# Twenty-two turns of the identity on TensorE before the first tile's turns

## What was changed

Between the wait for the identity and the wait for the attention, TensorE now waits for `att` to reach 11 and then transposes the identity 22 times into the first 128 columns of `acc_main[1]`. Nothing reads these results. The six turns of the tile and all that follows are as before.

```diff
+WARM_FROM = 11
+WARM_TURNS = 22
...
             pe.wait_ge(id_ready, 1)
+            pe.wait_ge(att, WARM_FROM)
+            for _ in range(WARM_TURNS):
+                nc.tensor.transpose(acc_main[1][:, 0:P], identity[:, :], identity[:, :])
             pe.wait_ge(att, ATT_OPS - 1)
             turn_whole(x_block, 0, x_turned, (att, ATT_OPS))
             phase(0, 0, 0, 1, 1, None, x_turns(1, 0), 0)
```

## The computation

```python
w = softmax(weight_gen)                      # over the 7 taps, per token and head
x = einsum('bshk,bskhg->bshg', w, x_unf)     # each token: itself and the 6 before it
h = x @ w_in1                                # 8192 x 192 @ 192 x 2048
g = where(h > 0, h, exp(min(h, 0)) - 1)
y = g @ w_out1                               # 2048 x 192
h = y @ w_in2
g = h * clip(h + 3, 0, 6) / 6
out = g @ w_out2
```

## Where the time went without the edit

| | |
|---|---|
| time, median of 3 runs | 1188.24 us |
| time of the profiled execution | 1188.7 us |
| its span | 1187.2 us |
| mean granted TensorE clock | 0.998 |
| TensorE matmul busy | 1159.1 us (98%) |
| TensorE weight load busy | 1057.6 us (89%) |
| DVE busy | 855.0 us (72%) |
| ACT busy | 751.4 us (63%) |
| GpSimd busy | 728.1 us (61%) |
| share of TensorE in the chain that ended last | 93% |

### One profiled run, no edit

The page is one execution under the profiler, slowest core; times in us unless marked ns, Lnnn a source line. Parts: engine busy times, 40 slices in busy tenths (PEclk is TensorE's granted clock), DMA queues, the critical chain, the costliest instruction groups (busy, mean ns, idle before and its releaser), DMA issues.

```text
span 1187.2 us, 27425 instructions
## 1 busy us (share of the span) xinstructions
PE 1159.1 (98%) x10080; PEld 1057.6 (89%) x10080; DVE 855.0 (72%) x1200; ACT 751.4 (63%) x1298; POOL 728.1 (61%) x554
## 2 busy tenths in 40 slices
PE   3999999999999999999999999999999999999998
PEld 2876899999998889999988898889999899988996
DVE  5779587795868868587795868868687795876442
ACT  4876666656566575666666656575665666666564
POOL 5879656565655656556565655656556565565563
PEclk9999999999999999999999999999999999999999
DMA  7311001000010000000010000000001010000000
GB/s 197 101 50 50 3 18 35 17 34 0 17 33 17 33 0 20 30 17 33 0 50 0 17 33 17 33 0 17 33 17 33 0 50 0 13 0 14 2 1 28
DMA packets 15694, 31.60 MB, mean 27 GB/s; under 512 B 1462, under 2 KB 9780, under 8 KB 15664
## 3 DMA queue, kind: packets, MB, share of 16 engines
q1 hardware_dynamic: 15664, 31.19, 8.2%
HBM read 24.89 MB, written 6.29 MB: 26 GB/s over the span
## 4 chain that ended last, share of the span: by engine, by line
PE 93%; DVE 3%; POOL 2%; ACT 1%; DMA 1%; issue 0%; SPq 0%; DVEq 0%; ACTq 0%
PE h L357 23%; PE h L374 20%; PE acc L406 16%; PE acc L416 13%; PE acc L387 10%; PE acc L396 9%; POOL g_lo L1071 1%; DMA x_tile<-in_x 1%; PE acc L456 1%; DVE tap L898 1%; PE acc L460 1%; DVE g_full L914 0%; DVE pre L905 0%; ACT g_hi L650 0%; DVE h L869 0%
## 5 line engine op out<-in xcount | busy, mean ns | idle before, releaser
L1071 POOL TENSOR_TENSOR g_lo<-g_full,g_hi 128x512 fp32r<-128x512 f32 x511 | 685.4, 1342 | 443.7 <-ACT g_hi L650 442.9
L650 ACT ACTIVATE g_hi<-g_full 128x512 fp32r<-128x512 f32 x512 | 322.6, 630 | 108.6 <-PE acc L416 99.7
L918 DVE SCALAR_TENSOR_TENSOR g_full<-pre,h 128x512 f32<-128x512 f32 x256 | 174.0, 680 | 138.5 <-ACT pre L637 138.4
L905 DVE TENSOR_SCALAR pre<-h 128x512 f32<-128x512 f32 x240 | 165.6, 690 | 142.0 <-PE h L374 141.0
L634 ACT ACTIVATE pre<-pre 128x512 f32<-128x512 f32 x240 | 151.9, 633 | 168.5 <-DVE pre L905 166.8
L637 ACT ACTIVATE pre<-h 128x512 f32<-128x512 f32 x256 | 153.4, 599 | 128.9 <-PE h L374 125.4
L357 PE MATMUL h<-feed_hi,in_lo 64*128 64x512 f32 x512 | 204.5, 399 | 2.3 <-DVE g_full L914 1.5
L374 PE MATMUL h<-feed_hi,in_lo 64*128 64x512 f32 x512 | 203.9, 398 | 0.0
L387 PE MATMUL acc<-g_lo,out_tail 64*128 64x512 f32 x508 | 199.8, 393 | 2.2 <-POOL g_lo L1071 2.2
L374 PE MATMUL h<-feed_tail,in_tail_hi 64*128 64x512 f32 x512 | 201.7, 394 | 0.0
L396 PE MATMUL acc<-g_lo,out_tail 64*128 64x512 f32 x508 | 201.6, 397 | 0.0
(11 more groups left out here) (123 smaller groups left out, 3275.4 us busy)
## 6 DMA issues: line engine op xcount, KB each, us to landing
x_tile<-in_x SPq DMA_DIRECT2D x14, 960.0 KB
result<-o_tile SPq DMA_DIRECT2D x16, 384.0 KB, 2.3
stage_out<-in_moe_w_out SPq DMA_DIRECT2D x8, 384.0 KB, 3.8
stage_in<-in_moe_w_in SPq DMA_DIRECT2D x8, 256.0 KB, 3.0
gen<-in_weight_gen SPq DMA_DIRECT2D x16, 112.0 KB, 2.3
stage_tail<-in_moe_w_in SPq DMA_DIRECT2D x16, 64.0 KB, 2.9
stage_tail<-in_moe_w_in SPq DMA_DIRECT2D x8, 128.0 KB, 3.4
x_tile<-in_x SPq DMA_DIRECT2D x1, 768.0 KB
```

Source lines behind the costliest of these rows:

```text
L650: nc.scalar.activation(g_hi[:, f % RING, :], g_full[:, f % RING, :], ACT.Copy).then_inc(hi_ready, 1)
L905: nc.vector.tensor_scalar(pre[:, f % RING, :], h_bank[f % RING][:, :], 0.0, None, ALU.min).then_inc(min_ready, 1)
L918: nc.vector.scalar_tensor_tensor(out=g_full[:, slot, :], in0=pre[:, slot, :], scalar=1.0, in1=h_bank[slot][:, :], op0=ALU.min, op1=ALU.mul ...
L1071: nc.gpsimd.tensor_tensor(g_lo[:, slot, :], g_full[:, slot, :], g_hi[:, slot, :].bitcast(F32), ALU.subtract).then_inc(lo_ready, 1)
```

## Timing with the edit

The kernel needs nearly the same time, 0.12% less.

| | before | after |
|---|---|---|
| median of 22 runs each | 1188.64 us | 1187.53 us |
| lowest to highest | 1188.15 to 1189.51 | 1185.36 to 1188.29 |
| ratio, 95% interval | | 0.9988 (0.9982 to 0.9993) |
| profiled execution, its span | 1188.7, 1187.2 us | 1186.35, 1184.8 us |

The change gains 1.1 us. The runs of the kernel after spread over 2.9 us, those of before over 1.4 us.

A forecast was written before the change was run, and what follows sets the result against it. TensorE was taken to bound the kernel, with 93% of the last-ending chain. A held clock would gain 0.7 + 2.0 - 0.1 = 2.6 us, a fallen one 0.5 to 1; likeliest 1.8, so 1186.4 us, range 1184.4 to 1188.8.

The forecast's parts named there:

- The range and the side: Whole kernel: 1184.4 to 1188.8 us; chances 0.38 faster by over 0.2%, 0.57 within 0.2%, 0.05 slower by over 0.2%.
- The slow pace as a cold clock: TensorE's first products: a matmul every 0.42 us or so per side means 1.2 GHz after idleness, though records say 1.00.
- What 22 turns take: Added turns on idle TensorE from 12:61 at the earliest: 0.22 us each, 4.84 us together, delaying real turns at most 0.15.
- The full gain: First tile, clock staying up: 0.7 us on its turns plus 2.0 up to the first h, less 0.1, gives 2.6.
- the two cases: Between turns and feed_lo: clock holds, gain 2.6 us, or falls again, 0.5 to 1 us left; likeliest between, 1.8.
- ACT and GpSimd as idle before the first h: First tile: both engines idle before the first h and follow it, so most of the 2.6 us passes to the end.
- The strongest way to the other side: Later busy stretch: one more at half clock costs 1.7 us; with no gain at the start, 1190 us; slower chance 0.05.

## Review

### Why the prediction came out as it did

**The cause, outright.** The change gained 1.1 us (1187.53 against 1188.64, ratio 0.9988) because TensorE was already at 2.4 GHz when the first tile's turns and products came. With one turn of the identity in place of 22, at the same place and behind the same wait, no gain was seen: the trace decides it, with 8.35 us from the start of the write of conv (the attention's output) to the first read of h, against 8.42 before and 7.36 or 5.98 with 22 turns; the time agrees (ratio 0.9999), though its interval, 0.999 to 1.0008, would not rule out the whole gain. The gain isn't larger for two reasons. TensorE then waits for ACT and DVE between the turns and the products, and in some executions the clock falls again: in one trace of the kernel after, it was at 0.50 from about 20.8 us to about 24 us, and the first h came only 1.06 us sooner. In another, of the same kernel, it held, and the first h came 2.44 us sooner. With 17 more turns of the identity in the two gaps (the bridged kernel) it held in both traces taken.

**How often the clock fell** can be told from the mean granted clock of a run: of the seven traces, the four with a stretch at 0.50 have a mean of 0.998 or less, the three without one 0.999. Over the runs that list it, it was 0.998 or less in 29 of 33 runs of the change, in 3 of 22 of the bridged kernel, in 4 of 11 with one turn, in 10 of 11 of the change with ACT's rounding of the tile moved ahead of its weight cuts, and in 5 of 48 of the kernel before on the two chips used later. So a clock that falls is the usual case of the change. The mean does not say where it fell: in the kernel with one turn, as in the trace of before, it fell only after 30 us, and in two of the three traces with 22 turns and nothing in the gaps it fell within the first h. The trace tells of the clock, the time less so. Of the 22 runs of the change in the main result the three with a mean of 0.999 took 1185.98 to 1186.58 us and the four with 0.996 took 1187.66 to 1187.99, but on another chip the run with 0.999 (1186.84) was no faster than the median; and on that chip the bridged kernel took 1186.12 us and the change 1186.45, a difference that these runs can't separate.

**The range and the side** were right: 1186.4 us was forecast, with 1184.4 to 1188.8, and within 0.2% as the likeliest outcome. The forecast gain of 1.8 us was 0.7 us too large.

**The slow pace as a cold clock.** The prediction read 0.42 us per product and side as 1.2 GHz, although the records call that stretch 1.00. This holds: after the turns of the identity the same products are 0.23 to 0.24 us apart (starts at 19.80, 20.04 and 20.27 in the first trace of the kernel after), while that trace's 22 turns pass from one pace to the other with nothing else changing.

**What 22 turns take.** They were put at 0.22 us each, 4.84 us, and a delay of at most 0.15 us. In the five traces with 22 turns they took 3.91, 3.97 and 4.27 us where the clock rose among them, and 4.93 twice where it did not. In the first three the tile's turns began 0.74 or 0.75 us after the start of the write of conv, as with one turn (0.75); in the other two they stood behind the added turns and began after 0.96. That is a delay of 0.12 us against the trace of before (0.84), within the forecast, and of 0.2 us against one turn.

**The full gain.** With the clock up throughout, 0.7 + 2.0 - 0.1 = 2.6 us were forecast. The trace in which it stayed up had 2.44 us at the first h. It is made of 0.73 us on the tile's turns (ACT's write of feed_hi, the high part of the tile, began 2.39 us after the start of conv before and 1.66 here) and of 1.71 us from the first product that reads feed_lo, the low part, to the first read of h (3.99 before, 2.28 here), where 2.0 was forecast. By the first y_sum of the first tile, at 78.23 us, 2.31 us are left (64.20 from conv before, 61.89 here), and at the last z_tail, at 1179.84, 1.69 us (1165.19 and 1163.50). So most of it passes on, as far as one trace tells: over the whole loop the same distance moved by 0.6 us with one turn, where nothing was gained at the start.

**The step that failed** is the weight given to the two cases. The prediction took 1.8 us as likeliest, in the middle between a clock that holds (2.6) and one that falls (0.5 to 1). Measured were 1.1 us, as the fall is the usual case, as far as the mean clock tells it (29 of 33 runs of the change). In the first trace the fall cost the second half of the first h (1.08 us saved behind the first product that reads feed_lo, where 1.71 were saved with the clock held), and the 0.7 us saved on the turns were lost too. The prediction took ACT and GpSimd as idle before the first h. In the last 3 us before it they are, but at the turns ACT is not: in the trace of before it cuts weights until 18.14 us, and the turns end at 18.88, so that an end 0.7 us sooner just meets the end of these cuts. In the first trace after, the weights had come later, and ACT began feed_hi 2.42 us after conv against 2.39 before. Where ACT was free, feed_hi came after 1.66 us. Putting ACT's rounding ahead of its weight cuts did not show this by itself, as the clock rose late in its trace; that ACT's cuts took back the 0.7 us is read from the traces, and no run shows it in the time.

**The strongest way to the other side** was mispriced. It took one more half-clock stretch like that after 31.6 us, at 1.7 us. That stretch is in the trace of before and not in the five with 22 turns, so its price can be read from how their distance from the trace of before changes between the first h, ahead of it, and the first y_sum, behind it: from 1.06 to 1.28 us in the first trace after (64.20 - 62.92), from 2.44 to 2.31 in the second, and by 0.1 to 0.3 us in the other three. It cost 0.3 us at most. TensorE at the full clock waits there for others instead, as its timeline of the kernel after shows:

```profile
32.30 0.49 PE L359 MATMUL h<-feed_hi,in_lo 64*128 64x512 f32 x1 [0.35 <-DVE g_full L921]
...
34.68 0.49 PE L389 MATMUL acc<-g_lo,out_tail 64*128 64x512 f32 x1 [0.27 <-POOL g_lo L1078]
```

That these waits are what makes the slow stretch cheap is my reading; no run takes them away.

### What to carry to other kernels

In all seven traces TensorE's first work of the launch ran at half pace (0.22 us a turn against 0.12 later), although the granted clock reads 1.00 there; read the spacing of the starts. Work of no use, in a wait that was there anyway, took this off the path, but the waits right behind gave part of it back in two of three traces: look at every gap between the filler and the first dense stretch, and at which other engine must be ready sooner for the gain to pass. Before taking a time from a single profile, subtract what differed before the change could act: here 1.49 us of 2.4 came from loads.

### What the runs showed that was not expected

- **The clock's rise and fall are not tied to the program.** By an estimate from the pace of the 22 turns, the rise came after about 2.9 us of them in one trace (13 at 0.22 and 9 at 0.12 make 3.94, against 3.91 measured), and in another only when four of the tile's turns had run slowly as well, 5.6 us after the first (16.96 - 11.38). After the same two gaps of 0.78 and 0.60 us the clock fell in one execution and held in another. This fits what the Trainium skill says on the page "TensorE: Matmul & The Clock Gate", in the part on the clock gate: the window over which TensorE's activity is watched is free-running and does not reset when a kernel starts, so the same kernel has more or fewer slow matmuls from run to run. The traces agree as to the rise (2.9 us of work in one, 5.6 in another). The wider spread of the times after the change (2.9 us against 1.4, and 2.8 against 1.9 on a second chip) may come from it, which no run isolates; on a third chip the kernel before itself spread over 3.5 us.
- **With the clock up, a weight load is next.** In the chain of the second trace of the change, behind the first h, ACT waits for the third weight chunk: a load of stage_out from 20.25 us, of 3.62 us, and behind it ACT's in_hi at 23.89. In the bridged kernel the same piece ends in ACT's in_hi at 23.80. The load is issued when GpSimd has cut the first chunk, which a faster TensorE does not hasten. Of the 2.44 us at the first h, 2.02 us are left at the second g_full (11.76 us after conv before, 9.74 in this trace).
- **The steady loop moves by itself.** With one turn the distance from before was 0.1 us at the first y_sum (64.20 - 64.08), but at the last z_tail, 1181.70 before and 1179.78 with one turn, it was 0.6 us (1165.19 - 1164.56 from conv). A single profile can't resolve a change of 1 us by its span.
